# Attention with a two-layer network and eight experts behind it: loads of the second pair of heads reordered, high and low parts of the last key block stacked, early product split by head, one-tile experts interleaved

## The edit

1. Loads and splits at the start: the load of Q for pair 1 must have landed before V of pair 0 and the decays of pair 1 are requested; K and Q of pair 2 are requested before V of pair 1, instead of in tile 5 of pair 0. GpSimd computes K's low part before it waits for Q, and splits Q and K of pair 2 before V of pair 1. The normalisation of the expert embeddings on VectorE goes from step 1 to step 5, and the steps that follow from it move too; the wait for it goes from the early to the late product.
2. The last key block (64 keys): VectorE writes the low part of the probabilities into the unused lower 64 partitions of the high part, and V's block carries its 64 keys twice, so that one product replaces two. ScalarE copies 64 partitions there.
3. The early product's second head is issued behind the fills of tile 7, and the copy of the early product by ScalarE goes from tile 7 to tile 8.
4. One-tile experts: the transposes of single j + 1 are issued three steps ahead of the end of j's second product, and those of single 0 between the two halves of the next one's first product. The parts of the hidden values have a buffer each.

```diff
             sp.wait_ge(cum_out, 16)
             load_c(0)
             load_q(1)
+            sp.wait_ge(q_in, 32)
             load_v(0)
             load_c(1)
+            load_k(2)
+            load_q(2)
             load_v(1)
             for n in range(STEPS + TAIL):
                 p, i = tile_of(n)
                 if i == 4 and 0 <= p - 2:
                     store_r(p - 2)
                 if i == 5 and p < PAIRS - 2:
-                    load_k(p + 2)
-                    load_q(p + 2)
+                    if p >= 1:
+                        load_k(p + 2)
+                        load_q(p + 2)
                     load_v(p + 2)
...
                 nc.gpsimd.tensor_scalar(kh[:, par, :], kraw[:], 1.0, 1.0, ALU.mult, ALU.mult).then_inc(k_h, 1)
-                pool.wait_ge(q_in, 16 * (p + 1))
-                nc.gpsimd.tensor_scalar(qh[:, par], qraw[:], 1.0, 1.0, ALU.mult, ALU.mult).then_inc(q_h, 1)
                 pool.wait_ge(k_h, p + 1)
                 nc.gpsimd.tensor_tensor(kl[:, par, :], kraw[:], kh[:, par, :].bitcast(F32),
                                         ALU.subtract).then_inc(k_l, 1)
+                pool.wait_ge(q_in, 16 * (p + 1))
+                nc.gpsimd.tensor_scalar(qh[:, par], qraw[:], 1.0, 1.0, ALU.mult, ALU.mult).then_inc(q_h, 1)
                 pool.wait_ge(q_h, p + 1)
                 nc.gpsimd.tensor_tensor(ql[:, par], qraw[:], qh[:, par].bitcast(F32), ALU.subtract).then_inc(q_l, 1)
 
                                    allow_small_or_imprecise_dtypes=True)
             x.then_inc(counts_ok, 1)
 
-
+            split_qk(2)
             split_v(1)
+
...
                 if k == 2 and p >= 1:
                     act.wait_ge(late_b, p)
-                nc.scalar.copy(stacked(pth, k), of_bank(k)).then_inc(pt_h, 1)
+                rows = D if k == FILLS - 1 else P
+                nc.scalar.copy(stacked(pth, k)[0:rows], of_bank(k)[0:rows]).then_inc(pt_h, 1)
 
             def copy_early(p):
                 act.wait_ge(early, p + 1)
                     for k in fills_of(i):
                         high(p, k)
                 p, i = tile_of(n)
-                if i == 7 and 0 <= p < PAIRS:
+                if i == 8 and 0 <= p < PAIRS:
                     copy_early(p)
                 if p - 1 in X_LOADED and i == 1:
                     split_x(X_LOADED.index(p - 1))
-                if n == 4:
+                if n == 9:
                     act.wait_ge(en_turned, 1)
-                    nc.scalar.copy(ent[:, :, 0:E], psum[:, RB, 0:KD * E].rearrange(
+                    nc.scalar.copy(ent[:, :, 0:E], psum[:, PY, 0:KD * E].rearrange(
                         "p (k e) -> p k e", e=E)).then_inc(ent_h, 1)
 
...
-            def relu_row(j):
+            def relu_row(j, h):
                 b = j % 2
+                if j >= 2:
+                    act.wait_ge(h1_turned, 2 * (j - 2) + h + 1)
+                act.wait_ge(up1, 2 * j + h + 1)
+                nc.scalar.activation(hrow[:, b, h, :], psum[:, UP1[b][h], :], ACT.Relu).then_inc(h1_ok, 1)
+
+            def high_one(j):
                 for h in range(2):
-                    if j >= 2:
-                        act.wait_ge(h1_turned, 2 * (j - 2) + h + 1)
-                    act.wait_ge(up1, 2 * j + h + 1)
-                    nc.scalar.activation(hrow[:, b, h, :], psum[:, UP1[b][h], :], ACT.Relu).then_inc(h1_ok, 1)
+                    act.wait_ge(h1_turned, 2 * j + h + 1)
+                    nc.scalar.copy(h1h[j % 2][:, 4 * h:4 * h + 4, :], psum[:, TURN1[h], :].rearrange(
+                        "p (f t) -> p f t", t=P)).then_inc(h1_h, 1)
 
             act.wait_ge(gate_ok, 1)
             full_group(0, dense_tiles(0), False)
             def single(j):
                 b = j % 2
                 with only_if(act, singles > j + 1):
-                    relu_row(j + 1)
-                for h in range(2):
-                    act.wait_ge(h1_turned, 2 * j + h + 1)
-                    nc.scalar.copy(h1h[:, 4 * h:4 * h + 4, :], psum[:, TURN1[h], :].rearrange(
-                        "p (f t) -> p f t", t=P)).then_inc(h1_h, 1)
+                    relu_row(j + 1, 0)
+                if j == 0:
+                    high_one(0)
+                with only_if(act, singles > j + 1):
+                    relu_row(j + 1, 1)
+                    high_one(j + 1)
                 tile = tile1[j] if j < 2 else field(act, j, TILE, NT - 1)
                 act.wait_ge(down1, j + 1)
                 act.wait_ge(stored1[b], 16 * (j // 2) + 16)
                                      scale=gate[:, bass.ds(tile, 1)]).then_inc(rows1_ok, 1)
 
             with only_if(act, singles > 0):
-                relu_row(0)
+                relu_row(0, 0)
+                relu_row(0, 1)
             first_two(act, singles, single)
 
...
             def low(p, k):
                 dve.wait_ge(pt_h, FILLS * p + k + 1)
-                nc.vector.tensor_tensor(stacked(ptl, k), of_bank(k), stacked(pth, k).bitcast(F32),
-                                        ALU.subtract).then_inc(pt_l, 1)
+                if k == FILLS - 1:
+
+                    last = stacked(pth, k)
+                    nc.vector.tensor_tensor(last[D:P], of_bank(k)[0:D], last[0:D].bitcast(F32),
+                                            ALU.subtract).then_inc(pt_l, 1)
+                else:
+                    nc.vector.tensor_tensor(stacked(ptl, k), of_bank(k), stacked(pth, k).bitcast(F32),
+                                            ALU.subtract).then_inc(pt_l, 1)
 
...
-                if n == 1:
+                if n == 5:
                     step(nc.vector.reciprocal(tau_inv[:], tau_sb[:]))
...
             def head(p, h, i0, ni, dst, signal):
-                todo = [(m, b) for m in (pth, ptl) for b in range(KB) if 2 * b < i0 + ni]
+                todo = [(m, b) for m in (pth, ptl) for b in range(KB if m is pth else KB - 1)
+                        if 2 * b < i0 + ni]
                 for n, (m, b) in enumerate(todo):
                     i = max(i0, 2 * b)
                     full = m[:, pt_at(b, i) + h * D:pt_at(b, i) + (h + 1) * D]
                 if signal is not None:
                     x.then_inc(signal, 1)
 
-            def attend_early(p):
+            def attend_early_a(p):
                 pe.wait_ge(pt_l, FILLS * p + 2)
                 pe.wait_ge(vsplit, p + 1)
-                pe.wait_ge(ent_ok, 1)
                 if p >= 1:
                     pe.wait_ge(x_late_b, p)
                 head(p, 0, 0, 4, psum[:, PX, 0:4 * D], None)
+
+            def attend_early_b(p):
                 head(p, 1, 0, 4, psum[:, PX, 4 * D:8 * D], early)
 
             def attend_late_a(p):
                 pe.wait_ge(pt_l, FILLS * (p + 1))
+                if p == 0:
+                    pe.wait_ge(ent_ok, 1)
                 if p >= 1:
                     pe.wait_ge(x_late_a, p)
...
                 if i == 6 and 0 <= p < PAIRS:
-                    attend_early(p)
+                    attend_early_a(p)
+                if i == 7 and 0 <= p < PAIRS:
+                    attend_early_b(p)
                 if i == 2 and 0 <= p - 1 < PAIRS:
...
-            def up_one(j):
+            def up_one(j, h):
                 b = j % 2
-                pe.wait_ge(x1_in[b], 32 * (j // 2) + 32)
+                if h == 0:
+                    pe.wait_ge(x1_in[b], 32 * (j // 2) + 32)
                 at = slice(b * P, (b + 1) * P)
-                for h in range(2):
-                    if j < 2:
-                        pe.wait_ge(h3_l, KE * DENSE + h + 1)
-                    else:
-                        pe.wait_ge(h1_ok, 2 * (j - 2) + h + 1)
-                    pe.wait_ge(p_l, CR + PIECES * (j + 1) + KD * (h + 1))
-                    for m in range(KD):
-                        x = three(psum[:, UP1[b][h], :], xh[:, 0, m, at], xl[:, 0, m, at],
-                                  e_h[buffer_of(j)][:, KD * h + m, :], e_l[buffer_of(j)][:, KD * h + m, :],
-                                  m == 0, m == KD - 1)
-                    x.then_inc(up1, 1)
-
-            def single(j):
-                b = j % 2
-                with only_if(pe, singles > j + 1):
-                    up_one(j + 1)
-                if j == 0:
-                    pe.wait_ge(rows_ok, TT * (DENSE + 1))
-                if j >= 2:
-                    pe.wait_ge(rows1_ok, j - 1)
+                if j < 2:
+                    pe.wait_ge(h3_l, KE * DENSE + h + 1)
+                else:
+                    pe.wait_ge(h1_ok, 2 * (j - 2) + h + 1)
+                pe.wait_ge(p_l, CR + PIECES * (j + 1) + KD * (h + 1))
+                for m in range(KD):
+                    x = three(psum[:, UP1[b][h], :], xh[:, 0, m, at], xl[:, 0, m, at],
+                              e_h[buffer_of(j)][:, KD * h + m, :], e_l[buffer_of(j)][:, KD * h + m, :],
+                              m == 0, m == KD - 1)
+                x.then_inc(up1, 1)
+
+            def turn_one(j):
                 for h in range(2):
```

(66 more changed lines are left out.)

## What the kernel has to compute

```python
def _attn_ref(q, k, v, f):
    scores = np.matmul(q, k.transpose(0, 1, 3, 2)) / np.sqrt(D)
    cum = np.cumsum(np.log(np.clip(f, 0.0001, 1.0)), axis=-1)
    scores = np.where(causal, -1e9, scores + cum[..., :, None] - cum[..., None, :])
    attn = np.exp(scores - np.max(scores, axis=-1, keepdims=True))
    attn = attn / (np.sum(attn, axis=-1, keepdims=True) + 1e-09)
    return np.matmul(attn, v)

def _moe_ref(x, w_in, w_out):            # 2304 x 512, 512 x 2048, 2048 x 512
    h = x @ w_in
    g = np.where(h >= 1, h, np.where(h <= -1, 0.0, (h + 1) ** 2 / 4))
    return g @ w_out

def _moe2_ref(x, expert_emb, tau, w1, w2):   # 8 experts, 512 x 1024 and 1024 x 512
    logits = normalised(x) @ normalised(expert_emb).T / tau
    expert_idx, gate_w = argmax(logits), the softmax of logits at expert_idx
    for e in range(8):
        mask = expert_idx == e
        out[mask] = gate_w[mask, None] * (np.maximum(x[mask] @ w1[e], 0.0) @ w2[e])
```

## The kernel as it stood

| | us |
|---|---|
| Median of 3 runs (lowest, highest) | 872.05 (871.83, 873.91) |
| Profiled execution: its own time / its span | 873.1 / 871.0 |
| TensorE matmul busy in the span | 843.6 (97%) |
| VectorE / ScalarE / GpSimd busy | 418.2 / 400.3 / 361.5 |
| Mean granted TensorE clock, share of full speed | 0.994 |

### One profiled run, no edit

The page is one execution under the profiler, slowest core; times in us unless marked ns, Lnnn a source line. Parts: engine busy times, 40 slices in busy tenths (PEclk is TensorE's granted clock), DMA queues, the critical chain, the costliest instruction groups (busy, mean ns, idle before and its releaser), DMA issues.

```text
span 871.0 us, 13892 instructions
## 1 busy us (share of the span) xinstructions
PE 843.6 (97%) x5082; PEld 789.4 (91%) x5083; DVE 418.2 (48%) x1002; ACT 400.3 (46%) x915; POOL 361.5 (42%) x366
## 2 busy tenths in 40 slices
PE   7999999999999999999999999999999999999995
PEld 4888888888999999999999999999998998998984
DVE  6677888887555544444445444455535110210201
ACT  6677777777566534434444444353332111211211
POOL 5755777884565411201201121074411492010384
PEclk9899999999999999999999999999999999999999
DMA  4767788884200121021021021342223354213140
GB/s 131 223 196 229 225 260 260 251 247 112 63 1 1 46 82 53 4 100 55 28 100 55 28 100 58 118 135 68 71 91 109 99 168 133 82 40 122 37 137 26
DMA packets 66335, 94.59 MB, mean 109 GB/s; under 512 B 6662, under 2 KB 42502, under 8 KB 66256
## 3 DMA queue, kind: packets, MB, share of 16 engines
q1 hardware_dynamic: 58160, 79.43, 30.4%
q10 hardware_dynamic: 6336, 9.44, 3.0%
q0 software_dynamic: 1760, 4.72, 1.4%
HBM read 69.82 MB, written 24.27 MB: 108 GB/s over the span
## 4 chain that ended last, share of the span: by engine, by line
PE 91%; ACT 3%; DVE 3%; issue 1%; DMA 1%; POOL 0%; SPq 0%; ACTq 0%; POOLq 0%
PE psum L1395 24%; PE psum L1397 24%; PE psum L1396 23%; PE psum L1369 6%; PE psum L1328 5%; PE psum L1353 5%; PE psum L1334 1%; DVE ptl L1045 1%; ACT pth L808 1%; ACT xo L814 1%; ACT pr L799 1%; PE psum L1338 1%; PE psum L1470 1%; PE psum L1454 0%; PE psum L1455 0%
## 5 line engine op out<-in xcount | busy, mean ns | idle before, releaser
L1395 PE MATMUL psum<-xh,winh 128*128 128x384 f32 x384 | 129.3, 337 | 0.7 <-ACT hpos L849 0.7
L1396 PE MATMUL psum<-xl,winh 128*128 128x384 f32 x384 | 128.4, 334 | 0.0
L1397 PE MATMUL psum<-xh,winl 128*128 128x384 f32 x384 | 128.4, 334 | 0.0
L1395 PE MATMUL psum<-gh,wouth 128*128 128x384 f32 x384 | 128.4, 334 | 0.0
L1397 PE MATMUL psum<-gh,woutl 128*128 128x384 f32 x384 | 128.3, 334 | 0.0
L1396 PE MATMUL psum<-gl,wouth 128*128 128x384 f32 x384 | 128.3, 334 | 0.0
L849 ACT ACTIVATE hpos<-psum,minus 128x384 f32<-128x384 f32 x96 | 55.9, 582 | 140.8 <-DVE hclip L1071 140.6
L1074 DVE TENSOR_TENSOR g<-hpos,hsq 128x384 f32<-128x384 f32 x96 | 66.8, 696 | 111.7 <-ACT hsq L851 111.7
L632 POOL TENSOR_TENSOR xst<-xst 128x384 f32<-128x384 f32 x24 | 24.3, 1012 | 176.5 <-DMA xst<-rinv_d 176.5
L799 ACT ACTIVATE pr<-pr,mmin 128x64 f32<-128x64 f32 (+2 forms) x144 | 81.6, 567 | 30.9 <-DVE mmin L1029 30.9
L1164 DVE SCALAR_TENSOR_TENSOR hl<-psum,hh 128x384 fp32r<-128x384 f32 x48 | 26.8, 558 | 139.5 <-ACT hh L882 139.5
(11 more groups left out here) (225 smaller groups left out, 1912.1 us busy)
## 6 DMA issues: line engine op xcount, KB each, us to landing
praw<-moe_w SPq DMA_DIRECT2D x48, 256.0 KB, 2.7
qraw<-q SPq DMA_DIRECT2D x16, 576.0 KB, 5.4
vraw<-vk SPq DMA_DIRECT2D x16, 320.0 KB, 3.0
xh<-yh_d SPq DMA_DIRECT2D x20, 256.0 KB, 4.1
xl<-yl_d SPq DMA_DIRECT2D x20, 256.0 KB, 4.4
kraw<-k SPq DMA_DIRECT2D x16, 288.0 KB, 4.3
c<-cum_d SPq DMA_DIRECT2D x32, 144.0 KB, 4.2
xa_d<-xo SPq DMA_DIRECT2D x16, 288.0 KB, 3.9
```

The source lines that it names most:

```text
L1395: nc.tensor.matmul(psum_at, ah, bh, start=start, stop=False)
L1396: nc.tensor.matmul(psum_at, ah, bl, start=False, stop=False)
L1397: return nc.tensor.matmul(psum_at, al, bh, start=False, stop=stop)
```

## Forecast, written ahead of the run

The prediction took TensorE, busy 97% of the span, with its work and waits to set the end; 3.5 + 6.8 + 3.3 + 1.7 + 2.0 = 17.3 us off 872.05 gave 855.0 us, between 850.0 and 862.5.

## Timing with the edit

Run time went down by 0.95%.

The kernel after took 864.77 us (median of 4 runs, 864.24 to 866.16) where the one before took 872.77 us beside it: a ratio of 0.9905, 95% interval 0.9885 to 0.9924, so 8.0 us or 0.9% faster. The profiled execution took 864.32 us, its span is 862.2 us, and the span before was 871.0 us. The direction was right, but the gain is less than half of the 17.3 us forecast, and 864.77 us lies above 862.5, the upper end of the range.

A forecast was written before the change was run, and what follows sets the result against it.

The forecast's parts named there:

- The products: Late heads: the stacked block removes one 64-column product from each, 32 in all, starting 0.11 us apart: 3.5 us.
- The moved head: Wait before tile 8's fills: second early head, behind tile 7's fills, covers 0.45 us of each 0.63 us: about 6.8 us.
- The start: Waits before scores of pairs 1 and 2: shorter GpSimd chain, earlier request, later embedding chain save 3.3 of 3.6 us.
- The clock: Behind the first wait: granted clock 0.57 for 8 us costs about 3.4 us; half a chance of avoiding it: 1.7 us.
- The single experts: Two waits for single experts' low parts, 2.4 us, are covered by interleaving; additional branches take something back: 2.0 us net.
- The way to a slower end: ScalarE's later copy delays next pairs 0.6 us, 15 times; late decays stall pair 1 some 4 us: 876 us; slower 0.02.

## Review

### Why the prediction was wrong

The main cause of the measured 8.0 us is threefold: the products taken away from TensorE, the interleaved single experts, and a shorter start. With two products for the last key block again, a pair of heads took 12.57 us instead of 12.36 (3.4 us in 16 pairs) and the kernel 868.64 us instead of 864.77; with the old order of the single experts it took 867.81 us, 3.0 us more; and the first scoring product of pair 3 comes 2.4 us earlier in the trace. In the two traces the last matmul ends 8.9 us earlier: 2.4 us up to pair 3, 3.8 us in the next twelve pairs and 2.9 us in the single experts. (Of each pair's 0.32 us the products make 0.21 and the moved head 0.11; the 2.4 us hold some 0.4 us of the products too, four late heads of 0.11 us each, an estimate.) Moving the second head of the early product, for which the largest term was forecast, gave 0.12 us a pair instead of 0.45.

- **The products, right.** Forecast were 32 products of 0.11 us, 3.5 us. Each pair got 0.21 to 0.22 us shorter by them, 3.4 us in 16 pairs; by the kernels' medians it is 3.9 us. TensorE had no slack here that would hide its own work.
- **The moved head, wrong, and the step that failed.** The prediction took the wait of 0.63 us before the fills of tile 8 to end a fixed time after the fills of tile 7, and reckoned that with 0.45 us of work moved from ahead of those fills to behind them, 0.45 us of it would be covered, 6.8 us in all. With the head put back and all else as after, a pair was 12.48 us instead of 12.36, and the kernel took 865.14 us instead of 864.77. The step that failed is the claim that those fills come 0.45 us earlier and the end of the wait with them, so that nothing else sets it. The head had not been idle filler where it stood: it covered the wait of the fills of tile 7 for the low part of fill 2. With the head gone these fills came only 0.25 us earlier, counted from the pair's first score, since TensorE now stood idle for 0.20 us ahead of them; then ScalarE took fill 4 only behind the exponential of the next pair's tile 1, which waits for VectorE, and so 3.28 us behind the first score instead of 3.37. The end of the wait moved by 0.11 us. From the fills of tile 5 to the first fill of the next pair, 6.5 us of each pair's 12.36, TensorE, ScalarE and VectorE hand fills on to each other; work of TensorE placed inside this stretch fills one hole or another and changes little, work taken away outside of it counts in full.
- **What shortens that stretch.** To let ScalarE copy fill 4, the first of tile 7, ahead of that exponential won 0.15 us at the fill of tile 8 and lost it again at the next pair's first fill (pair 12.37 us, kernel 865.15 us). To clear its way up to fill 6, of tile 8, as well made early pairs 12.22 us, which shows that ScalarE's order is one link; in later pairs VectorE came to fill 4 up to 0.2 us later (12.33 to 12.41 us a pair, 12.69 once), where an addition of VectorE lasted as long as a GpSimd instruction beside it, and the kernel gained nothing (867.04 us in the median, 863.5 to 875.4). That GpSimd is the cause there is read from the traces and was not tested by itself.
- **The start, half right.** Forecast were 3.3 us of waits and 1.7 us of clock, 5.0 us; the trace shows 2.4 us up to the first score of pair 3. The wait before pair 1 ends 1.4 us earlier, by GpSimd's shorter chain: it began to split Q at 13.83 us instead of 13.87, and what was left to do behind that was less. That holding back the other loads until Q had landed brought Q no sooner fits all seven traces with the new start, where the split of Q begins between 13.43 and 14.27 us; neither part was tested by itself. A further 3.2 us came in pair 1, whose 16.97 us became 13.73. In it 1.3 us are the wait that stood before the first score of pair 2 and is gone. The rest, about 2 us, fits the clock, at half speed, 1.2 GHz, for 6.8 us before (granted clock 0.57 over 20 to 28 us) and at full speed, 2.4 GHz, after (1.00). The forecast had priced the low clock at 3.4 us; where pair 2 ran at a granted clock of 0.58 from 36 to 44 us (the kernel with fill 4 copied first) it took 17.10 us instead of 14.97, so that the price was 2.1 us. Then 2.3 us were given back: TensorE stood idle for 2.7 us in pair 2, because SyncE requested the decays of pair 2 only behind a load that waited for V of pair 1 to be split, and V of pair 1 now came behind Q and K of pair 2 on GpSimd. That request went out at 30.29 us, only 1.1 us later than before, but pair 2 began 4.7 us earlier and now needed the decays that much sooner. With the request for the decays ahead of that load, pair 2 took 12.36 us instead of 14.97 and the kernel 861.77 us. The prediction looked at the data that came earlier; a stall by late decays it had only as its way to a slower end, and in pair 1.
- **The clock, open in part.** That the smaller gap at the start avoids the low clock is seen in the profile of after but is not settled. The order of loads and splits up to 20 us is the same in the kernel after and in the six with one edit: five of their profiles have a granted clock of 1.00 from 20 to 28 us, as after, and two have 0.79 (the one with the decays of pair 2 requested first, and the one with ScalarE's order changed over the whole stretch); the kernel before was profiled once. Behind the idle time in pair 2 the clock stayed at 1.00 in the profile of after, but was 0.58 and 0.57 from 36 to 44 us with fill 4 copied first and with two products for the last key block. The low clock followed idle time of TensorE in each of these, but not every such time. The Trainium skill, page "TensorE: Matmul & The Clock Gate", Part 1, describes a gate that passes half of the clock's pulses when the array has not been busy enough; the half rate and its place behind idle time agree with that.
- **The single experts, undersized.** Forecast were 2.4 us of waits less something for added branches, 2.0 us. Measured are 2.9 us in the trace (26.6 to 23.7 us), and the kernel with their old order took 3.0 us more. The waits that the profile names are 1.1 and 1.3 us, but from the transposes to the next product it was 2.1 and 2.3 us and is 0.8 us each time now; no cost of the branches is seen.
- **The way to a slower end** did not come about: the copy of the early product in its new place held up no fill of the next pair by 0.6 us (from the matmul before that fill to the fill it is 0.19 us before and 0.18 us after). Only its other half, decays that come late, was real, in pair 2 and not in pair 1.

### What to carry to other kernels

When work is moved into a wait, ask what it covered where it stood, and follow the chain of releases over the whole period, not over one link: measure the period from one fixed instruction to the same one of the next period, since a wait that shrinks in one place may open in another. When a queue that works in order gets a load moved forward, look at each request behind it and at what its waits now stand behind. Work that is taken off the busiest engine outside such a relay counted in full here (0.21 us a pair of the 0.22 forecast).

### What the runs showed of the hardware that was not expected

- VectorE's addition on 9 columns of SBUF took 0.17 us alone, and 0.6 or 0.95 us when a GpSimd instruction was running: it ended when that instruction ended (123.55 to 124.55 us on GpSimd, 123.63 to 124.58 on VectorE). The Trainium skill, page "SBUF — State Buffer", section Terms, says that the two share a pair of ports by an exclusive lock held for the whole instruction; these durations agree. VectorE's subtractions from PSUM beside it were not lengthened so (0.69 us for 512 columns throughout).
- A 64-column product that was taken away gave half of its 0.11 us in its own place and half in the score behind it, whose distance to the next fell from 0.32 to 0.26 us (96.16 to 96.48 before, 92.58 to 92.84 after).
- Q of pair 1 landed no sooner when the 0.6 MB of other requests right behind it were held back: it was used from 13.87 us on with them, and from 13.83 us on without them, in seven kernels between 13.43 and 14.27.
